# Query features from one fp32 projection spread by a 0/1 matrix, with the calls in another order

## What was changed

The 64 numbers (a and b of four heads, eight each) of a query chunk come from one fp32 matmul with `wk`, which is now stored twice side by side, so that they stand on partitions 0 to 63 and again on 64 to 127 of a PSUM bank. ScalarE rounds the first 64 partitions from PSUM, VectorE puts the rest on the other 64, once per chunk. Four fp32r passes with a 0/1 matrix (two pairs of heads, a and b) spread and add the two parts. The rounding and split of the old query weight go away. All engines' lists of calls and the list of loads are re-ordered; `wk` is now loaded first and q of batch 0 after k and the 0/1 matrix.

```diff
-        wk_sb = sb("wk_sb", [P, 64])
-        wq_sb = [sb(f"wq_{x}", [P, 2, 2, P], F32R) for x in ("hi", "lo")]
+        wk_sb = sb("wk_sb", [P, P])
+        ex_sb = sb("expand_r", [P, 2, 2, P], F32R)
...
         def q_part(b, c):
-            return (q_next if aside(b) else h1_part)[c % 2]
+            return (q_next if aside(b) else h1_part)[c % 2][:, 0, :]
+
+        def ab_bank(b):
+            return SP[3] if b else XP[1]
...
-            def q_round(b, c, p):
+            def ab_round(b, c):
 
                 i = b * NC + c
-                t0, tn = CHUNKS[c]
-                if c == 0 and p == 0:
-                    act.wait_ge(ld_q[b % 2], 16 * (b // 2 + 1))
-                    if b >= 2:
-                        act.wait_ge(h1_used, K1 * NC * b)
-                elif c >= 2 and p == 0:
+                tn = CHUNKS[c][1]
+                act.wait_ge(ab_proj, i + 1)
+                if c == 0 and b >= 2:
+                    act.wait_ge(h1_used, K1 * NC * b)
+                elif c >= 2:
                     act.wait_ge(qa_done, PAIRS * (i - 1))
-                f = slice(64 * p, 64 * p + 64)
-                act.activation(q_part(b, c)[f, p, 0:tn], stream(b)[f, t0:t0 + tn], ACT.Copy).then_inc(q_rounded, 1)
+                act.activation(q_part(b, c)[0:64, 0:tn], ab_bank(b)[0:64, 0:tn], ACT.Copy).then_inc(q_rounded, 1)
...
-            def q_rest(b, c, p):
+            def ab_rest(b, c):
 
                 i = b * NC + c
-                t0, tn = CHUNKS[c]
-                f = slice(64 * p, 64 * p + 64)
-                g = slice(64 - 64 * p, P - 64 * p)
-                dve.wait_ge(q_rounded, PAIRS * i + p + 1)
-                nc.vector.tensor_tensor(q_part(b, c)[g, p, 0:tn], stream(b)[f, t0:t0 + tn],
-                                        q_part(b, c)[f, p, 0:tn].bitcast(F32), ALU.subtract).then_inc(q_split, 1)
+                tn = CHUNKS[c][1]
+                dve.wait_ge(q_rounded, i + 1)
+                nc.vector.tensor_tensor(q_part(b, c)[64:P, 0:tn], ab_bank(b)[0:64, 0:tn],
+                                        q_part(b, c)[0:64, 0:tn].bitcast(F32), ALU.subtract).then_inc(q_split, 1)
...
+            def ab(b, c):
+
+                i = b * NC + c
+                t0, tn = CHUNKS[c]
+                if c == 0:
+                    if b == 0:
+                        pe.wait_ge(ld_wk, 16)
+                    pe.wait_ge(ld_q[b % 2], 16 * (b // 2 + 1))
+                if b >= 2 and c == 0:
+                    pe.wait_ge(gate_done, NC * K2 * (b - 2) + K2)
+                elif b:
+                    pe.wait_ge(phiq_done if c == 0 else qb_copied, PAIRS * i)
+                elif c:
+                    pe.wait_ge(q_split, i)
+                mm(ab_bank(b)[:, 0:tn], wk_sb[:], stream(b)[:, t0:t0 + tn], True, True).then_inc(ab_proj, 1)
+
             def query(b, c, p):
...
                 for x, bank, done in ((1, qb(b, p), qb_done), (0, qa(b, p), qa_done)):
-                    q = q_part(b, c)[:, p, 0:tn]
-                    mm(bank[:, 0:tn], wq_sb[0][:, p, x, :], q, True, False)
-                    mm(bank[:, 0:tn], wq_sb[1][:, p, x, :], q, False, True).then_inc(done, 1)
+                    mm(bank[:, 0:tn], ex_sb[:, p, x, :], q_part(b, c)[:, 0:tn], True, True).then_inc(done, 1)
...
             keys(0)
+            ab(0, 0)
+            ab(0, 1)
             query(0, 0, 0)
             query(0, 0, 1)
             kv(0, 0)
             kv(0, 1)
             query(0, 1, 0)
+            ab(0, 2)
             query(0, 1, 1)
             numden(0, 0)
+            center_w1()
             query(0, 2, 0)
             query(0, 2, 1)
-            center_w1()
             numden(0, 1)
             numden(0, 2)
+            ab(1, 0)
             keys(1)
```

More of the change, by code:

```diff
@@ L33, with mixer_kernel @@
 BASE = SCRATCH + 128
-def mixer_kernel(nc, qT, kT, vN, wk, wq, dft_s, cos_d, sin_d, center, w1, w2, w_in, wT, b_sp, w_out, out):
+def mixer_kernel(nc, qT, kT, vN, wk, expand, dft_s, cos_d, sin_d, center, w1, w2, w_in, wT, b_sp, w_out, out):
     ctx = ExitStack()
@@ L430, in _ @@
             u_rest(1, 1)
+            w_rest_of(6, 2)
+            sq_rest(1, 0)
+            w_rest_of(7, 0)
+            u_rest(1, 2)
+            w_rest_of(7, 1)
+            w_rest_of(7, 2)
             v_rest(0, 1)
-            sq_rest(1, 0)
             x2_rest(0, 2)
-            u_rest(1, 2)
             sq_rest(1, 1)
@@ L684, in raw_round, with expand_round @@
             def raw_round(n):
[L686 to L690, removed]
+                raw, parts = ((wi_raw, wi_sb), (w2_raw, w2_sb))[n]
+                act.wait_ge(ld_raw, 32)
                 act.activation(parts[0][:], raw, ACT.Copy).then_inc(raw_rounded, 1)
+            def expand_round():
+                act.wait_ge(ld_expand, 16)
+                act.activation(ex_sb[:], ex_raw, ACT.Copy).then_inc(ex_ready, 1)
             def w1_round():
@@ L794, in _ @@
-            hidden(0, 2, 3)
             u_round(1, 0)
             u_round(1, 1)
-            v_std_of(0, 1)
-            v_std_of(0, 2)
             u_round(1, 2)
             v_relu_of(0, 3)
+            round_w(7)
+            square(1, 0)
+            v_std_of(0, 1)
+            x2_round(0, 2)
+            v_std_of(0, 2)
+            square(1, 1)
             v_round_of(0, 1)
-            square(1, 0)
-            x2_round(0, 2)
+            v_round_of(0, 2)
+            v_std_of(0, 3)
+            deviation(1, 0)
@@ L818, in _ @@
             hidden(1, 0, 2)
-            v_std_of(0, 5)
-            v_round_of(0, 4)
             hidden(1, 0, 3)
             v_relu_of(0, 7)
+            v_std_of(0, 5)
+            v_std_of(0, 6)
+            v_round_of(0, 5)
             hidden(1, 1, 0)
             hidden(1, 1, 1)
-            v_std_of(0, 6)
-            v_round_of(0, 5)
+            v_std_of(0, 7)
+            x2_round(1, 0)
+            v_relu_of(0, 8)
+            v_round_of(0, 6)
+            v_round_of(0, 7)
             hidden(1, 1, 2)
-            x2_round(1, 0)
@@ L1441, in _ @@
             v_norm(1, 5)
+            h1_rest(2, 1, 0)
+            v_stats(1, 6)
+            v_stats(1, 7)
+            v_norm(1, 6)
             add_mlp(2, 0)
[L1443 removed]
             h1_rest(2, 1, 1)
[L1445 to L1446 removed]
             v_stats(1, 8)
@@ L1870, in _ @@
             kv(1, 0)
+            ab(1, 1)
+            center_u(0, 0)
             kv(1, 1)
-            center_u(0, 0)
+            query(1, 1, 0)
             center_u(0, 1)
-            query(1, 1, 0)
+            variance(0, 0)
+            query(1, 1, 1)
             center_u(0, 2)
-            numden(1, 0)
+            ab(1, 2)
             up(0, 0, 0)
             up(0, 0, 1)
-            query(1, 1, 1)
+            query(1, 2, 0)
+            numden(1, 0)
             down(0, 0, 0)
-            variance(0, 0)
             up(0, 0, 2)
@@ L1919, in _ @@
             down(0, 2, 3)
+            center_u(1, 0)
+            center_u(1, 1)
+            variance(1, 0)
+            spatial(0, 0, 0, 0, 1)
+            v_half(0, 4)
+            spatial(0, 0, 3, 0, 1)
             spatial(0, 0, 2, 0, 1)
-            center_u(1, 0)
             spatial(0, 0, 1, 0, 1)
-            center_u(1, 1)
-            v_half(0, 4)
-            spatial(0, 0, 0, 0, 1)
-            spatial(0, 0, 3, 0, 1)
-            variance(1, 0)
+            spatial(0, 0, 2, 1, 2)
+            spatial(0, 0, 1, 1, 2)
@@ L1952, in _ @@
-            spatial(0, 0, 1, 3, 4)
             up(1, 1, 1)
-            spatial(0, 0, 0, 4, 5)
             v_half(0, 8)
+            spatial(0, 0, 2, 3, 5)
+            spatial(0, 0, 3, 3, 4)
+            spatial(0, 0, 0, 5, 6)
+            down(1, 1, 0)
+            down(1, 1, 1)
             up(1, 1, 2)
-            down(1, 1, 0)
-            spatial(0, 0, 2, 3, 5)
+            gate_u(0, 0, 0)
+            up(1, 1, 3)
+            spatial(0, 0, 2, 5, 6)
             spatial(0, 0, 1, 4, 5)
-            down(1, 1, 1)
@@ L2119, in _ @@
-            spatial(1, 0, 0, 3, 4)
-            down(2, 1, 1)
-            up(2, 1, 3)
-            down(2, 1, 2)
-            spatial(1, 0, 1, 3, 4)
-            up(2, 2, 0)
-            spatial(1, 0, 2, 3, 4)
+            spatial(1, 0, 2, 3, 4)
+            down(2, 1, 1)
+            up(2, 2, 0)
+            down(2, 1, 2)
+            spatial(1, 0, 0, 3, 4)
+            gate_u(1, 0, 0)
+            down(2, 1, 3)
+            spatial(1, 0, 0, 4, 5)
+            up(2, 2, 1)
+            spatial(1, 0, 0, 5, 6)
@@ L2173, in _ @@
+            gate_u(1, 1, 1)
+            project(1, 0, 2)
+            query(3, 0, 0)
+            spatial(1, 1, 0, 1, 5)
+            query(3, 0, 1)
+            spatial(1, 1, 0, 5, 6)
+            spatial(1, 1, 1, 2, 3)
+            ab(3, 1)
+            spatial(1, 1, 0, 6, 7)
+            spatial(1, 1, 1, 3, 4)
+            kv(3, 0)
+            spatial(1, 1, 1, 4, 5)
+            spatial(1, 1, 0, 7, 9)
+            project(1, 0, 3)
             kv(3, 1)
-            spatial(1, 1, 2, 0, 1)
```

(131 more changed lines are left out.)

1020 lines of the change are left out of this document (455 added, 565 removed).

## The program it belongs to

```python
def phi(x):                                   # S1, S2: 8 x 32
    a = np.einsum('rd,bhsd->bhsr', S1, x)
    b = np.einsum('rd,bhsd->bhsr', S2, x)
    return np.einsum('bhsi,bhsj->bhsij', a, b).reshape(*x.shape[:-1], 64)
q_p, k_p = phi(q), phi(k)
kv = np.einsum('bhsf,bhsd->bhfd', k_p, v); z = np.sum(k_p, axis=2)
x = np.einsum('bhsf,bhfd->bhsd', q_p, kv) / (np.einsum('bhsf,bhf->bhs', q_p, z)[..., None] + 1e-6)
...                                           # 4 heads side by side: 128 numbers per token
u = x + np.real(fft(fft(x, axis=tokens), axis=features))
x2 = u + np.maximum(norm(u) @ w_ch1, 0) @ w_ch2
h = np.maximum(x2 @ w_in, 0); hu, hv = h[..., :512], h[..., 512:]
out = (hu * (w_spatial @ norm(hv) + b_spatial)) @ w_out
```

## Baseline

| | before |
|---|---|
| timed runs, median | 466.29 us |
| profiled execution, its own time | 467.57 us |
| its span, granted TensorE clock | 465.8 us, 0.985 of full speed |
| TensorE busy | 447.5 us (96%), 2486 matmuls |
| VectorE, ScalarE, GpSimd busy | 229.3, 195.3, 113.2 us |
| chain that ended last | PE 91%; DMA 2%; DVE 2%; ACT 2%; issue 1%; POOL 1% |

### Its profile

How to read it: one execution, slowest core, us unless ns; L and a number is a source line. 1 busy time by engine, 2 the same in 40 slices (tenths; PEclk the granted TensorE clock), 3 DMA queues, 4 the chain that set the end, 5 groups by cost and what they waited for, 6 DMA issues and landing times.

```text
span 465.8 us, 6561 instructions
## 1 busy us (share of the span) xinstructions
PE 447.5 (96%) x2486; PEld 411.4 (88%) x2486; DVE 229.3 (49%) x491; ACT 195.3 (42%) x422; POOL 113.2 (24%) x113
## 2 busy tenths in 40 slices
PE   4979989799999999999999999999999999999997
PEld 4858867699989998999989898999999999999996
DVE  1676798767544453486544451576921017621100
ACT  3576696875332441654423242464621115421111
POOL 4026485462400100442501000333420004330000
PEclk9978999899999999999999999999999999999999
DMA  6682043030100000000230000000000000000000
GB/s 191 184 243 81 23 161 98 1 96 3 49 0 18 0 1 15 2 1 1 70 91 18 0 1 0 18 0 17 0 1 17 1 15 2 1 17 0 18 17 15
DMA packets 16356, 17.35 MB, mean 37 GB/s; under 512 B 9727, under 2 KB 13763, under 8 KB 16325
## 3 DMA queue, kind: packets, MB, share of 16 engines
q1 hardware_dynamic: 16325, 16.93, 12.1%
HBM read 14.70 MB, written 2.23 MB: 36 GB/s over the span
## 4 chain that ended last, share of the span: by engine, by line
PE 91%; DMA 2%; DVE 2%; ACT 2%; issue 1%; POOL 1%; SPq 0%; DVEq 0%; ACTq 0%
PE spatial L1579 51%; PE hidden L1579 21%; PE front L1579 20%; DMA stream<-qT 1%; DMA stage<-wT 1%; POOL w_lo L351 1%; DVE early L1111 0%; DVE stream L1198 0%; DVE stream L1194 0%; DVE bst L1251 0%; ACT w_hi L499 0%; ACT w_tb L502 0%; DVE h_hi L1135 0%; ACT w_ta L503 0%; ACT stream L561 0%
## 5 line engine op out<-in xcount | busy, mean ns | idle before, releaser
L1579 PE MATMUL spatial<-w_hi,v_hi 128*128 128x352 f32 (+1 forms) x384 | 135.7, 353 | 0.0
L1579 PE MATMUL spatial<-w_hi,v_lo 128*128 128x352 f32 (+1 forms) x384 | 125.8, 328 | 0.0
L1579 PE MATMUL spatial<-w_lo,v_hi 128*128 128x352 f32 (+1 forms) x384 | 125.7, 327 | 0.0
L1272 DVE TENSOR_TENSOR late<-spatial,late 128x352 f32<-128x352 f32 (+1 forms) x48 | 25.5, 534 | 106.4 <-PE spatial L1579 76.4
L1579 PEld LDWEIGHTS spatial<-w_hi,v_hi 128*128 128x128 f32 x384 | 72.3, 188 | 5.1 <-DVE late L1272 0.3
L1579 PEld LDWEIGHTS spatial<-w_lo,v_hi 128*128 128x128 f32 x384 | 72.4, 189 | 4.3
L1579 PEld LDWEIGHTS spatial<-w_hi,v_lo 128*128 128x128 f32 x384 | 72.2, 188 | 0.0
L389 POOL TENSOR_TENSOR v_lo<-vn,v_hi 128x512 fp32r<-128x512 f32 x32 | 41.7, 1311 | 64.5 <-ACT v_hi L666 64.5
L675 ACT ACTIVATE late<-hidden 128x352 f32<-128x352 f32 (+1 forms) x40 | 18.7, 467 | 74.5 <-PE hidden L1579 63.9
L377 POOL TENSOR_TENSOR x_lo<-stream,x_hi 128x352 fp32r<-128x352 f32 (+1 forms) x12 | 12.8, 1067 | 99.4 <-ACT x_hi L634 68.6
L1579 PE MATMUL hidden<-late,wo_sb 128*128 128x352 f32 (+1 forms) x96 | 35.9, 468 | 0.0
(11 more groups left out here) (205 smaller groups left out, 847.0 us busy)
## 6 DMA issues: line engine op xcount, KB each, us to landing
stage<-wT SPq DMA_DIRECT2D x8, 544.0 KB, 3.5
stream<-qT SPq DMA_DIRECT2D x4, 544.0 KB, 5.8
v_sb<-vN SPq DMA_DIRECT2D x8, 256.0 KB, 4.7
early<-kT SPq DMA_DIRECT2D x3, 544.0 KB, 3.6
out<-late SPq DMA_DIRECT2D x8, 176.0 KB, 1.8
ds_sb<-dft_s SPq DMA_DIRECT2D x1, 1164.5 KB
out<-late SPq DMA_DIRECT2D x4, 192.0 KB, 1.9
early_next<-kT SPq DMA_DIRECT2D x1, 544.0 KB, 4.1
```

What stands on the lines that cost most here:

```text
L1272: nc.vector.tensor_tensor(gT[:, d, 0:tn], s_bank(c, d)[:, 0:tn], u_sb[:, i % 2, 0:tn], ALU.mult).then_inc(gate_done, 1)
L1579: return nc.tensor.matmul(out, lhsT, rhs, start=start, stop=stop)
```

## Timing with the edit

New time over old: 1.0205, so slower.

The changed kernel takes 476.37 us, median of four runs (474.6 to 477.04), against 466.43 us for the kernel before (four runs): ratio 1.0205, 95% interval 1.0172 to 1.0238. It is 9.9 us slower. The profiled execution of the changed kernel was the quickest of the four, 474.6 us; so the two traces show 6.9 us of the 9.9 (spans 472.7 and 465.8 us).

The account below looks back on a forecast made before the run. TensorE, 96% busy, was taken to bound the kernel. Savings of 0.5 (columns), 1.5 (helpers), 1 (wait for ScalarE) and 1 us (clock) sum to 4 us, less 1 us for the opening: 463.3 us, range 458.5 to 466.5.

Parts of the forecast that it names:

- The helpers: VectorE's single rest and ScalarE's single rounding of q per chunk, mainly in batch 1, were to save 1.5 us at the end.
- The opening: At the start, the longer way from q to its features was to cost 1 us.
- The wait for ScalarE before the last numerator: Of this 2.06 us wait of TensorE, moving the rounding of `w_in` was to take about 1 us off.
- The clock: TensorE's clock might stay up behind that wait, giving as much as 4 us; a quarter, 1 us, was counted.
- TensorE's columns: Per chunk, one fp32 matmul and four passes replace eight passes; over twelve chunks about 0.5 us less.
- The rival that was named: Batches 1 to 3: projection and factors share one bank, exposing about 1 us in several chunks, 469 us; slower had 0.15.

Follow-up runs that it names:

- q early and the opening unlocked: Changed kernel with q of batch 1 loaded before v, k of batch 0 before `wk`, half its keys times values earlier, second projection later: 470.4 us.

## Looking back

### Why the prediction was wrong

Forecast was a kernel 3 us faster (463.3 us, from 466.3), by cheaper helpers of VectorE and ScalarE in the first 100 us and a shorter wait at 27 us. Measured was one 9.9 us slower, 476.4 us. The helpers' work did shrink, by the size expected; what was missed is where the re-ordered lists put the new operation, and what it waits for there: the load of q of batch 1 alone accounts for 4.6 of the 9.9 us.

- **The main cause was missing from the sum: when q of batch 1 lands against when it is first needed.** The new fp32 projection of batch 1 stands ahead of batch 1's keys on TensorE's list, so q is needed at 31.5 us, and no longer only behind keys and Fourier stage. Its load stood third on SyncE's list, behind v of batch 1, which must wait for batch 0's keys times values, and behind a table; it was issued at 24.74 us and landed 9.80 us later. TensorE waited 3.10 us, and the keys of batch 1, which needed none of it, began only behind the projection, at 36.03 us. With that one load moved ahead of v and the table the wait was gone, the Fourier stage began 4.2 us earlier, and the kernel took 471.7 us: 4.6 of the 9.9 us, a part of it the lower clock, at which projection and keys no longer ran. The diff of TensorE's list (the projection ahead of keys) and the list of loads could have been laid beside each other; the forecast priced only durations. The Trainium skill, "TensorE: Matmul & The Clock Gate", section "The mechanism", says that matmuls start and end strictly in order; the trace agrees, with keys at 36.03 us behind a projection that started at 34.59.

- **The opening was mis-sized.** One us was taken off for the longer way from q to its features; the first product of keys and values started 2.45 us later (15.79 against 13.34 us). The first keys wait 5.76 us for k (the wait before the first matmul was 4.6 us before the change), since `wk` is loaded first; the second chunk's projection waits 1.79 us, because both chunks share one PSUM bank and the first one's rest stands on VectorE's list behind 2.62 us of keys' features. With k first, half the keys times values pulled ahead and the second projection put back, on top of the early q, the kernel took 470.4 us against 471.7 (intervals that overlap: likely, not shown).

- **The wait for ScalarE before the last numerator was misread.** It was to become 1 us shorter, since the rounding of `w_in` moves away. It is 2.06 us before and after. In the kernel before, the copy that ended the wait started at 26.83 us on ScalarE and the rounding at 27.32 us, behind it: the moved work was never in that wait. The releaser that the timeline names should have been looked up on ScalarE's own timeline.

- **The clock didn't stay up.** One us was counted for it. TensorE was busy 7.62 us of the 10 before 30 us (6.96 before the change), and the clock fell all the same: 0.50, the lower level of 1.2 GHz, from 32 to 42 us, as it had been from 29 to 39 us in the kernel before.

- **TensorE's columns: right that they hardly count.** Half a us was forecast; with either kind of features in the new lists (the changed order of calls and loads) TensorE is busy 449.2 us.

- **The helpers: about right, and given back.** VectorE is busy 10.8 us less and ScalarE 6.9 us less over the kernel; of VectorE's rests of q of batch 1, from which some 4 us were forecast, 4.5 us are gone (6.05 us before, 1.59 after). At 50 to 80 us TensorE's idle time falls from 2.82 to 1.00 us, where 1.5 us was forecast. But at 80 to 120 us it rises from 3.38 to 5.46 us. With the new features in the old lists it is 3.38 us there, with the old features in the new lists 5.49: the order of calls loses it, not the features. Pulling other products of TensorE forward, doing the weight preparation earlier, and both together (469.9, 470.8 and 473.3 us, all with q early and the opening unlocked, which took 470.4 us without them) took nothing off. The waits there are 1.9 us for GpSimd's rest of u and 1.7 us that end 0.1 us behind GpSimd's rests of the squares, where the kernel before has 2.3 us for VectorE's rest of its hidden tile; with other products pulled forward it became 4.7 us for GpSimd's rest of v, and with the weights prepared earlier 3.85 us for the squares, whose rounding then stood behind those of the weights on ScalarE. Which call this hangs on was not isolated; with q early and the opening unlocked 3.5 us of the loss remain, and this stretch is the place where most of the idle time is that the kernel before did not have. In the traces some 2 us are lost behind the start of the Fourier product over tokens of batch 0: from there to the end it is 426.0 us before, 428.2 in the changed kernel and 428.3 with q early.

- **The rival that was named** (projection and factors share a bank in batches 1 to 3, about 1 us in several chunks, 469 us) had the side right and the place wrong. Between 120 and 460 us TensorE is idle 0.81 us in all in the changed kernel, and none of the waits that its profile shows from 36 us on is for that bank. With the new features in the old lists a chunk's way from projection to features is waited for once, 2.0 us; whether the shared bank is the reason was not tested.

- **Neither half explains it alone.** The old features in the new lists took 474.6 us (8.3 slower), the new features in the old lists 474.4 us (7.5 slower), both 476.4 (9.9 slower). Each half seems to break the fit of lists and operations in its own way (argued from the longest new waits, not tested): the old features in the new lists wait 3.5 us for rests of q at the opening, the new features in the old lists 2.0 us for batch 1's query features on VectorE, the whole change 3.1 us for q of batch 1. These losses do not add, so the wait for q is the largest single cause in the changed kernel, with 4.6 us when it is taken out of it, and not the only way in which this change can lose.

### What to carry to other kernels

When a change puts a new operation on a queue that works in order, look first at when each of its inputs arrives there, on the issuing queue's own list too: here one load in the wrong place cost nearly half of the loss, and everything behind it stood with it. A saving on helpers that are not the bottleneck shows only until the next wait; ask which engine ends that one. And read the releaser's own timeline before counting on a shorter wait: what stands behind the releaser isn't in the wait. Work that is taken off one engine's crowded stretch has to go somewhere: weight roundings moved forward stood ahead of the squares on ScalarE, and TensorE stood idle 7.0 us there instead of 5.5.

### What the runs showed of the hardware

What a fall of the clock costs can be estimated within one kernel. The kernel with early q and the opening unlocked ran in 468.36 us once, with a mean granted clock of 0.996, and in 470.37 to 470.43 us three times, at 0.982 to 0.985: about 2 us at the end go with the lower clock. Only the first was profiled; that in the others the clock fell in the first 50 us, as in the traces of the kernel before and of the changed kernel, is likely and not shown. Nor does the mean clock alone set the time: with q early alone, two executions at 0.993 took 468.97 and 471.84 us. In these windows (length, PE, PEld, DVE, ACT, POOL, clock, DMA) its execution of 468.36 us stands here:

```profile
31.00:50.00 19.00, 16.43 (x104) 14.14 (x103) 12.24 (x27) 12.15 (x21) 8.76 (x8) 1.00 0.31 105
```

and the kernel before here, whose TensorE is busy throughout at 0.79 of its clock:

```profile
31.00:50.00 19.00, 19.00 (x101) 17.23 (x101) 13.79 (x26) 11.48 (x20) 7.42 (x7) 0.79 0.26 95
```

With 2.57 us less busy time the first holds about as many matmuls: part of what looks like busy time is the clock.

The rest of q, 352 elements on 64 partitions, took VectorE 1.18 us from two SBUF operands while GpSimd ran and 0.52 us at 50.16 us, when GpSimd stood. From the timeline of the kernel before:

```profile
41.77 2.77 POOL L351 TENSOR_TENSOR w_lo<-stage,w_hi 128x384 fp32r<-128x384 f32 x3 [1.94 <-ACT w_hi L499]
...
43.74 1.18 DVE L1135 TENSOR_TENSOR q_next<-stream,q_next 64x352 fp32r<-64x352 f32 x1
```

With one operand in PSUM, as in the changed kernel, it took 0.52 us beside a running GpSimd (58.58 to 62.27 us):

```profile
58.58 3.69 POOL L355 TENSOR_TENSOR w_lo<-stage,w_hi 128x352 fp32r<-128x352 f32 x4
...
60.36 0.52 DVE L1124 TENSOR_TENSOR q_next<-spatial,q_next 64x352 fp32r<-64x352 f32 x1
```

Batch 1's six rests of q took 6.05 us in the kernel before; at 0.52 to 0.55 us each they would have taken 3.2 us, an estimate from the rows without contention. So about 2.9 of the 4.5 us saved there are the end of this contention. The Trainium skill, "SBUF — State Buffer", section "Who interferes with whom", says that a VectorE instruction with two inputs in SBUF contends with a GpSimd instruction that reads SBUF, and one with at most one such input, outside the two-port modes, doesn't; the trace agrees, 1.18 against 0.52 us.
